# Weighted-value products of sparse attention issued in four groups per head pair in place of six

### What is the reference?

```python
def _attn_ref(q, k, v, tau):
    scale = 1.0 / np.sqrt(q.shape[-1])
    scores = scale * np.matmul(q, k.transpose(0, 1, 3, 2))
    thresh = np.max(scores, axis=-1, keepdims=True) - tau
    scores = np.where(scores >= thresh, scores, -1000000000.0)
    scores = scores - np.max(scores, axis=-1, keepdims=True)
    attn = np.exp(scores)
    attn = attn / (np.sum(attn, axis=-1, keepdims=True) + 1e-09)
    return np.matmul(attn, v).astype(np.float32)

# x: (2304, 512), the heads side by side
def _moe_ref(x, w_gate, w_val, w_out, rms_g):
    rms = np.sqrt(np.mean(x * x, axis=-1, keepdims=True) + 1e-06)
    xn = x / rms * rms_g
    g = xn @ w_gate
    silu = g * (1.0 / (1.0 + np.exp(-g)))
    val = xn @ w_val
    return (silu * val @ w_out).astype(np.float32)
# the second layer is the same without the norm
```

### What was edited?

Only the order of TensorE's work in a step is changed: the units `v0` to `v9` stand in four groups (three, two, three, two) in place of six (two, two, one, two, two, one). No instruction is added or removed, and `SCALAR_ORDER` stays.

```diff
-TENSOR_ORDER = (("q", "t0", "v0", "v1", "t1"), ("q", "t2"), ("q", "v2", "v3", "t3"),
-                ("q", "t4", "v4", "t5"), ("q", "v5", "v6"), ("t6", "q", "t7"),
-                ("q", "v7", "v8", "t8"), ("q", "t9"), ("q", "t10", "v9"))
+TENSOR_ORDER = (("q", "t0", "v0", "v1", "v2", "t1"), ("q", "t2"), ("q", "t3"),
+                ("q", "t4", "v3", "v4", "t5"), ("q",), ("t6", "q", "v5", "v6", "v7", "t7"),
+                ("q", "t8"), ("q", "t9"), ("q", "t10", "v8", "v9"))
 SCALAR_ORDER = (("e", "t0", "h0", "t1"), ("e", "h1", "t2"), ("e", "t3"),
                 ("e", "t4"), ("e", "v0", "t5", "h2", "t6"), ("e", "t7", "w0"),
                 ("e", "t8"), ("e", "t9", "w1"), ("e", "t10", "v1"))
```

### Where does the old version spend its time?

One profiled execution on the slowest core, in us unless ns is written; L12 is line 12 of the kernel. 1 busy time (PEld: TensorE's weight loads), 2 busy tenths in 40 slices (PEclk: granted clock), 3 DMA queues, 4 the chain that ended last, 5 costly groups with the idle time before them and its releaser, 6 DMA issues.

```text
span 1258.2 us, 23852 instructions
## 1 busy us (share of the span) xinstructions
PE 1220.9 (97%) x9008; PEld 1135.1 (90%) x9008; DVE 538.5 (43%) x1160; ACT 453.5 (36%) x889; POOL 278.2 (22%) x257
## 2 busy tenths in 40 slices
PE   5899999999999999999999999999999999999998
PEld 4666666666899999999999999999999999999997
DVE  6899999987462222222222226332221212122221
ACT  5787778787532121212122134322121212111120
POOL 4667667665340000000000015320000000000000
PEclk9999999999999999999999999999999999999999
DMA  5355555453421010110101033411001010101011
GB/s 127 99 131 128 132 127 129 119 131 84 112 68 39 2 38 4 34 38 0 38 0 38 0 105 109 130 34 39 15 24 38 0 38 0 38 0 38 0 20 19
DMA packets 114776, 71.05 MB, mean 56 GB/s; under 512 B 62641, under 2 KB 99505, under 8 KB 114737
## 3 DMA queue, kind: packets, MB, share of 16 engines
q1 hardware_dynamic: 114576, 70.21, 21.9%
q10 hardware_dynamic: 160, 0.30, 0.1%
HBM read 47.48 MB, written 14.16 MB: 49 GB/s over the span
## 4 chain that ended last, share of the span: by engine, by line
PE 87%; DVE 6%; issue 4%; ACT 1%; POOL 1%; DMA 0%; SPq 0%; DVEq 0%; POOLq 0%
PE psum L616 16%; PE psum L617 16%; PE psum L618 16%; PE psum L631 8%; PE psum L633 8%; PE psum L632 8%; PE psum L524 5%; PE psum L495 5%; PE psum L545 3%; DVE row_sum_eps L882 3%; DVE probs L873 2%; PE psum L550 1%; ACT probs_t L716 1%; POOL probs L1016 1%; PE psum L574 0%
## 5 line engine op out<-in xcount | busy, mean ns | idle before, releaser
L616 PE MATMUL psum<-xs_hi,w_hi_a 128*128 128x288 f32 x1024 | 303.1, 296 | 0.0
L617 PE MATMUL psum<-xs_lo,w_hi_a 128*128 128x288 f32 x1024 | 302.1, 295 | 0.0
L618 PE MATMUL psum<-xs_hi,w_lo_a 128*128 128x288 f32 x1024 | 301.1, 294 | 0.0
L957 DVE TENSOR_TENSOR h_raw<-silu,psum 128x288 f32<-128x288 f32 x192 | 87.2, 454 | 481.7 <-PE psum L618 462.0
L787 ACT ACTIVATE silu<-psum 128x288 f32<-128x288 f32 x192 | 79.1, 412 | 542.3 <-PE psum L618 542.2
L631 PE MATMUL psum<-h_hi,wo_hi 128*128 128x288 f32 x768 | 227.1, 296 | 0.0
L633 PE MATMUL psum<-h_hi,wo_lo 128*128 128x288 f32 x768 | 226.5, 295 | 0.0
L632 PE MATMUL psum<-h_lo,wo_hi 128*128 128x288 f32 x768 | 226.2, 294 | 0.0
L618 PEld LDWEIGHTS psum<-xs_hi,w_lo_a 128*128 128x128 f32 x1024 | 192.9, 188 | 0.0
L616 PEld LDWEIGHTS psum<-xs_hi,w_hi_a 128*128 128x128 f32 x1024 | 191.9, 187 | 0.4 <-issue 0.4
L617 PEld LDWEIGHTS psum<-xs_lo,w_hi_a 128*128 128x128 f32 x1024 | 192.3, 188 | 0.0
(11 more groups left out here) (68 smaller groups left out, 1564.1 us busy)
## 6 DMA issues: line engine op xcount, KB each, us to landing
k_raw<-kT SPq DMA_DIRECT2D x30, 288.0 KB, 4.5
q_stack<-q_split SPq DMA_DIRECT2D x60, 144.0 KB, 2.5
w_raw<-wg SPq DMA_DIRECT2D x24, 256.0 KB, 4.1
w_raw<-wv SPq DMA_DIRECT2D x24, 256.0 KB, 4.7
w_raw<-wo SPq DMA_DIRECT2D x24, 256.0 KB, 2.8
x_raw<-x SPq DMA_DIRECT2D x8, 576.0 KB, 4.2
y<-sq_y SPq DMA_DIRECT2D x8, 576.0 KB, 3.3
x_raw<-y SPq DMA_DIRECT2D x8, 576.0 KB, 4.1
```

The lines of the kernel that those rows point to most:

```text
L616: pe.matmul(dst, w_hi, xs_hi[:, k, :], start=(k == 0), stop=False)
L617: pe.matmul(dst, w_hi, xs_lo[:, k, :], start=False, stop=False)
L618: mm = pe.matmul(dst, w_lo, xs_hi[:, k, :], start=False, stop=(k == KT - 1))
L957: dve.tensor_tensor(h_raw[:, f % 2, :], silu[:, f % 2, :], psum[:, V_BANK + f % 2, 0:CH], ALU.mult).then_inc(s_h, 1)
```

### What were the times without the change?

| | us |
|---|---|
| time, median of 3 (1259.61 to 1260.71) | 1259.76 |
| profiled execution, its own time | 1260.06 |
| span of the profiled execution | 1258.2 |
| PE busy in the span | 1220.9 (97%) |
| DVE busy | 538.5 (43%) |
| ACT busy | 453.5 (36%) |
| POOL busy | 278.2 (22%) |

### What was predicted before the run?

A loop through TensorE and VectorE, neither alone, was taken to bound the attention step. t3's 0.3 to 0.5 us delay and h2's 0.1 made about 0.45 us over 13 or 14 steps, 6 us: 1265.5 us, range 1256.5 to 1269.5.

### What happened to the run time?

Slower: a run takes 0.97% more time than it did.

The changed kernel takes 1272.05 us (median of four, 1271.65 to 1273.24) against 1260.06 us for the kernel before in the same session: ratio 1.0097, 95% interval 1.0082 to 1.0112. It is 12.0 us slower; the forecast of 1265.5 us was 5.7 us above the 1259.76 us known when it was made.

The account below looks back on a forecast made before the run.

Parts of the forecast that it names:

- The direction and the loop: Attention step: a loop through TensorE and VectorE bounds it, growing by about 0.45 us; slower given a chance of 0.70.
- the stretch that the forecast called slack: Slots 4 and 6, where TensorE has slack before its wait on VectorE, so a switch saved there does not count.
- v8 and v2 ahead of t1: TensorE from slot 8's q: one more unit takes 0.5 to 0.56 us, moving t1 from 216.25 to about 217.3.
- the slack in slots 4 and 6: TensorE has slack in these slots before its wait on VectorE; the same switch saved lies there.
- t3 behind ScalarE's copy of t2: Slot 2: t3 awaits that copy, starting near 220.3 in place of 219.83, given as 0.3 to 0.5 us later.
- v3 ahead of t5: TensorE's slot 3: v3 placed before t5 delays ScalarE's h2 by another 0.1 us.
- the path that the forecast named: TensorE runs from slot 8's q to slot 3's q, whose scores lead to the next h2; no size given.
- The saved switches: Between slot 8's q and slot 3's q, the switch into and out of v2 and v3 goes, perhaps 0.2 us a step.

### Why was the prediction right in direction and wrong in size?

**The main cause of the outcome.** TensorE goes through nine slots a step. Each has a group of scores (q); between them stand the transposed groups (t), which share one PSUM bank and wait for ScalarE's copies, and ten units of value products (v), eight long and two short (v4, v9). The change takes v8 and v3 out of places where their time was hidden and puts them where a dependency loop counts it. The loop runs from the q of slot 8, which waits for a mask of VectorE, through TensorE's slots 0 to 4, ScalarE's rounding h2, GpSimd's low part of k, and VectorE's addition to the row sums, which is held until GpSimd is done, to the next mask. From that q to h2 it took 11.69 us before and 12.57 us after, from h2 to the next such q 6.73 and 6.72 us, and the step grew from 18.53 to 19.41 us, the same 0.88 us; 13 to 14 full steps make 11.4 to 12.3 us of it, and 12.0 us were measured. In the changed kernel, with v8 alone put back the time was 1264.25 us, with v3 alone 1269.73 us, and with both 1261.17 us, a ratio of 1.0007 to the kernel before.

**The direction and the loop: right.** Removing the hold (the addition left out, or h2 done earlier) made the kernel before 6 us faster each time, 1254.15 and 1254.27 us. Moving v5 and v6 within the stretch that the forecast called slack changed nothing (1.0003).

**v8 and v2 ahead of t1: right.** The forecast put t1 at 217.3 us on the clock of the trace before; measured from the same q it came at 217.35. v8 alone, moved into slot 8 of the kernel before, cost 8.5 us. The time it left in slot 6 came back as a wait for VectorE's masks, as the forecast said of the slack in slots 4 and 6.

**t3 behind ScalarE's copy of t2: mechanism right, size too low.** The forecast said that t3 comes 0.3 to 0.5 us later, and 0.35 us of this is in its sum; t3 came 0.56 us later, after a wait of 0.51 us for that copy. The forecast's own time for t3, 220.3, was 0.47 us later than 219.83, so the sum took less than its own working gave. Doing h1 earlier gave back 0.34 us a step, since the bank's shortest round trip, 1.34 us, remained.

**v3 ahead of t5: the term that failed most.** The forecast gave h2 "another 0.1" us, without a working; it was 0.32 us. Measured from the q of slot 3, t5 moved from 2.14 to 2.77 us, 0.63 us later. Before, ScalarE's copy of t5 was held by its own row of work behind the scores of slot 3, the path that the forecast named, and t5 had 0.32 us to spare (its copy started 1.02 us after it, where 0.70 us is what the changed kernel needs). v3 used that up, and from then on h2 waited for t5 and no longer for the scores. The unit was dearer than forecast (0.63 us in place of 0.5 to 0.56 us), and the rest of the error lies in the room that ScalarE had. Together 0.56 and 0.32 us make the 0.88 us; the forecast had 0.45 us, hence half the loss.

**The saved switches.** The forecast counted a switch of 0.2 us saved, for TensorE alone. The rows give 0.11 us: without its wait t3 would have started 7.53 us after the q of slot 8 in place of 7.64 us (q at 226.79, plus the 0.61 us from a q to the next t in the kernels with short copies, less 219.87), and the wait hid that. From their start to the next instruction one long unit takes 0.63 to 0.64 us, two take 1.12 and three 1.60 us, so each group of long units costs some 0.15 us on top of 0.48 us a unit. It does so whatever follows: v3 before the short v4 takes 0.63 us, and v7 left alone before a transposed group also 0.63 us. The long units stand in four groups before (two each) and in four after (three, one, three, one), since v4 and v9 are of another form, so joining v3 and v8 to them saved nothing. The Trainium skill, TensorEngine Tiling (Array Packing), section Key Properties, says that changing the tiling mode drains TensorE. The rows fit this, since the long units are shown as 128*64, the short ones as 64*64 and their neighbours as 128*128; the drain itself is not seen in them.

**What the forecast did not see: nothing was hidden behind the loop.** With the hold cut in both by an early h2, the changed order still cost 13 us (1267.37 against 1254.27 us). Two more paths lengthen with it. One is the single transpose bank: two groups with one q between them start 1.34 us apart, while TensorE alone needs 1.02 us, as measured with copies cut to a quarter. Cutting the copies took the cost of the changed order from 13.1 to 8.3 us. The other is the gap between scores: three units between two q's starve VectorE (idle for 1.21 us in the trace), which then holds up a later q through its mask. With short copies and ScalarE's roundings out of the way, 0.44 us a step of cost was left; the chain of waits goes through these masks, but no run took them away, so their share is not shown.

**The hold itself.** In the kernel before, VectorE's addition stood from 225.12 until 227.32 us, and GpSimd's instruction ran from 224.65 to 227.29:

```profile
225.12 2.20 DVE L882 TENSOR_SCALAR row_sum_eps<-row_sum 128x5 f32<-128x5 f32 x1
```

VectorE's masks and row maxima, with PSUM among their inputs, kept their usual times beside the same instruction: a mask took 0.81 us (from 224.28), and in the kernel without the addition a row maximum took 0.76 us (220.63, inside 219.37 to 222.03). The Trainium skill, SBUF — State Buffer, section Who interferes with whom, says that a VectorE tensor_scalar may enter a two-port mode, and that such an instruction and one of GpSimd exclude each other for its whole length. The rows agree with that.

### What carries over to other kernels?

Where engines wait for each other in a loop, count work by position: ahead of the place where an engine waits anyway it was free here, and behind it all of it was paid. Then ask of each move how much room the next engine has, and what it waits for once that room is gone: here v3 turned h2's wait from the scores to t5. Filler work that hides a single buffer's round trip is best spread out, one piece into each gap; gathered into bursts it can leave other gaps bare and starve the next engine. The gain from spreading shows only once the loop is cut: by itself, with v8 kept ahead of the wait, it changed nothing (0.9994). A small instruction in the loop that is held by another engine's long one can be worth as much as the order of large ones: moving one rounding on ScalarE made this kernel 6 us faster, and with the units spread 7.7 us.

### What did the runs show of the hardware that was not expected?

- VectorE's addition of a constant to 5 numbers a partition took 2.20 us beside GpSimd's two-input instruction, and 0.17 us away from it. Its reciprocal of the same 5 numbers took 0.19 us in the middle of one (219.85 us, within 219.37 to 222.03 us), and over its 32 times no more than 0.192 us. The threshold's tensor_scalar of one number a partition took 0.17 us inside the same GpSimd instruction (at 219.96 us), and never over 0.215 us in the kernel before.
- A unit of products of the same shape costs 0.48 us behind its like and 0.63 us alone, whether the 64-row form or a transposed group follows.
